# Block 0 of a two-layer token mixer: plain f32 output sums and |h|(|b1||h|+|b0|) on GpSimd

**Trace summary.** How to read it: one execution, slowest core, us unless ns; L and a number is a source line. 1 busy time by engine, 2 the same in 40 slices (tenths; PEclk the granted TensorE clock), 3 DMA queues, 4 the chain that set the end, 5 groups by cost and what they waited for, 6 DMA issues and landing times.

```text
span 1236.8 us, 19336 instructions
## 1 busy us (share of the span) xinstructions
PE 1200.6 (97%) x5234; PEld 977.6 (79%) x5234; DVE 1166.7 (94%) x1878; ACT 1169.7 (95%) x2197; POOL 1130.1 (91%) x892
## 2 busy tenths in 40 slices
PE   6977999999999999999999999999999999999998
PEld 4644888888888888888888888888888888888876
DVE  8999999999999999999999999999999999999933
ACT  6899999999999999999999999999999999999954
POOL 7889999999999999999999999999998999966664
PEclk9999999999999999999999999999999999999999
DMA  8763241233223133321412333132333221010000
GB/s 198 177 144 67 51 87 39 55 73 88 60 56 78 39 75 73 73 60 48 94 45 61 73 81 67 44 74 57 68 73 73 61 52 44 14 22 23 5 22 18
DMA packets 64774, 80.79 MB, mean 65 GB/s; under 512 B 15832, under 2 KB 42200, under 8 KB 64408
## 3 DMA queue, kind: packets, MB, share of 16 engines
q1 hardware_dynamic: 63464, 77.59, 27.1%
q0 software_dynamic: 1200, 1.97, 1.3%
HBM read 57.49 MB, written 9.98 MB: 55 GB/s over the span
## 4 chain that ended last, share of the span: by engine, by line
PE 90%; DVE 4%; ACT 2%; issue 2%; POOL 1%; DMA 0%; DVEq 0%; ACTq 0%; POOLq 0%
PE h L757 9%; PE acc L774 9%; PE acc L764 9%; PE acc L771 9%; PE acc L768 9%; PE acc L765 9%; PE h L761 9%; PE h L758 9%; PE h L759 9%; PE h L760 9%; DVE early L1262 1%; DVE early L1256 0%; DVE early L1286 0%; ACT early L1009 0%; DVE q_recip L1270 0%
## 5 line engine op out<-in xcount | busy, mean ns | idle before, releaser
L684 POOL TENSOR_TENSOR g_lo<-late,g_hi 128x512 fp32r<-128x512 f32 x255 | 343.8, 1348 | 57.9 <-ACT g_hi L1046 39.5
L674 POOL TENSOR_TENSOR g_lo<-early,g_hi 128x512 fp32r<-128x512 f32 x256 | 345.5, 1350 | 4.4 <-ACT g_hi L1023 4.4
L757 PE MATMUL h<-x_hi,w_in_hi 128*128 128x512 f32 x511 | 202.5, 396 | 19.9 <-DVE early L1286 18.9
L1294 DVE SCALAR_TENSOR_TENSOR late<-late,h 128x512 f32<-128x512 f32 x256 | 174.9, 683 | 42.2 <-ACT late L1034 40.9
L764 PE MATMUL acc<-g_hi,w_out 128*128 128x512 f32 x512 | 200.9, 392 | 0.8 <-DVE x_lo L1300 0.7
L771 PE MATMUL acc<-g_lo,w_out 128*128 128x512 f32 x512 | 199.9, 391 | 1.4 <-POOL g_lo L674 1.4
L774 PE MATMUL acc<-g_lo,w_out 128*128 128x512 f32 x512 | 199.6, 390 | 1.2 <-POOL g_lo L674 1.2
L765 PE MATMUL acc<-g_hi,w_out 128*128 128x512 f32 x512 | 199.5, 390 | 0.0
L768 PE MATMUL acc<-g_hi,w_out 128*128 128x512 f32 x512 | 199.5, 390 | 0.0
L758 PE MATMUL h<-x_lo,w_in_hi 128*128 128x512 f32 x511 | 199.1, 390 | 0.0
L759 PE MATMUL h<-x_hi,w_in_lo 128*128 128x512 f32 x511 | 199.0, 389 | 0.0
(11 more groups left out here) (114 smaller groups left out, 2415.8 us busy)
## 6 DMA issues: line engine op xcount, KB each, us to landing
mix_w<-mix_weights SPq DMA_DIRECT2D x75, 192.0 KB
mix_w<-mix_weights SPq DMA_DIRECT2D x75, 144.0 KB
x_win<-in_x SPq DMA_DIRECT2D x15, 393.0 KB, 3.1
mix_w<-mix_weights SPq DMA_DIRECT2D x60, 96.0 KB
mix_w<-mix_weights SPq DMA_DIRECT2D x60, 72.0 KB
late<-late SPq DMA_DIRECT2D x32, 128.0 KB, 2.3
out_y<-late SPq DMA_DIRECT2D x16, 256.0 KB, 2.0
x_tail_hi<-tail_hi SPq DMA_DIRECT2D x60, 64.0 KB, 2.0
```

The source lines that it names most:

```text
L674: nc.gpsimd.tensor_tensor(g1_lo[p][:, :], neg_g[p], g1_hi[p][:, :].bitcast(F32), ALU.subtract).then_inc(g1_lo_ready, 1)
L684: nc.gpsimd.tensor_tensor(g2_lo[p][:, :], gate[p], g2_hi[p][:, :].bitcast(F32), ALU.subtract).then_inc(g2_lo_ready, 1)
L757: pe.matmul(out[:, :], w_hi[:, cols], hi[:, :], start=True, stop=False)
```

**Timings so far.**

| what | value |
|---|---|
| time, median of 3 | 1240.7 us (1238.79 to 1241.12) |
| span of the profiled execution | 1236.8 us |
| TensorE busy | 1200.6 us (97%) |
| VectorE busy | 1166.7 us (94%) |
| ScalarE busy | 1169.7 us (95%) |
| GpSimd busy | 1130.1 us (91%) |
| TensorE's share of the chain that ended last | 90% |
| granted TensorE clock, by fortieths of the span | 0.9 or more of full speed |

**Computes.**

```python
# x: (2, 4096, 192) mixed causally with 7 taps, softmax weights per head -> 8192 tokens x 192
def _moe_ref(x, w_in, w_out, a, b):           # layer 1, w_in 192x2048, w_out 2048x192
    h = x @ w_in
    P = a[0] + a[1] * h + a[2] * h * h + a[3] * h * h * h
    Q = 1.0 + np.abs(b[0]) * np.abs(h) + np.abs(b[1]) * h * h
    g = P / (Q + 1e-06)
    return g @ w_out
def _moe2_ref(x, w_in, w_out):                # layer 2, same sizes
    h = x @ w_in
    g = h * np.clip(h + 3.0, 0.0, 6.0) / 6.0
    return g @ w_out
```

**Change tried.** For block 0's layer 1, g and w_out are not split: two plain f32 multiplies, one of 128 and one of 64 output rows, sum from neg_g and from the unsplit weights in their staging slots, two chunks behind the hidden product (four for the split form). Since the staging slots are read for longer, w_out2's two halves are loaded after output sum 8 and 16 of block 0, and their splits move to other chunks. The sum of the last 64 columns is then whole, so one DMA doubles it where two exchanged halves, and GpSimd's addition goes for block 0. The denominator of block 0 is made as den=|h| and slope=|b1||h|+|b0| on ScalarE, and GpSimd multiplies the two; VectorE's sign step and ScalarE's second absolute value go for block 0. ScalarE's rounding of g and GpSimd's rest of g go for block 0. The dummy multiplies go from 45 to 15.

```diff
@@
         g2_hi = [sb(f"g2_hi{i}", [P, BLOCK], F32R) for i in (0, 1)]
-        g2_lo = [sb(f"g2_lo{i}", [P, BLOCK], F32R) for i in (0, 1)]
+        g2_lo0 = sb("g2_lo0", [P, BLOCK], F32R)
+        slope = early_use("slope", [P, BLOCK])[:, :]
+        g2_lo = [g2_lo0, sb("g2_lo1", [P, BLOCK], F32R)]
         ident_r = sb("ident_r", [P, P], F32R)
@@
         den_abs = sem("den_abs")
+        slope_ready = sem("slope_ready")
+        den_product = sem("den_product")
         log_ready = sem("log_ready")
@@
 
+        PLAIN = NC
+        PLAIN_LAG = 2
         OUT1_LAG = 4
@@
         TAIL_HI = {9: ((1, 0),), 10: ((1, 1),), 13: ((1, 2),), 20: ((1, 3),)}
-        OUT_HI = {1: ((0, 0),), 3: ((0, 1),), 5: ((0, 2),), 7: ((0, 3),), 11: ((1, 0),), 15: ((1, 1),), 16: ((1, 2),), 17: ((1, 3),)}
-        OUT_LO = {2: ((0, 0),), 3: ((0, 1),), 8: ((0, 2),), 9: ((0, 3),), 13: ((1, 0),), 19: ((1, 1),), 20: ((1, 2),), 21: ((1, 3),)}
+        OUT_HI = {1: ((0, 0),), 3: ((0, 1),), 5: ((0, 2),), 7: ((0, 3),), 11: ((1, 0),), 15: ((1, 1),), 20: ((1, 2), (1, 3),)}
+        OUT_LO = {2: ((0, 0),), 3: ((0, 1),), 8: ((0, 2),), 9: ((0, 3),), 13: ((1, 0),), 16: ((1, 1),), 21: ((1, 2),), 22: ((1, 3),)}
         EXP_1, SUM_1, RECIP_1, SCALE_1 = 0, 0, 2, 4
@@
         BUSY_HEAD = (0, 0, 3, 3, 3, 3, 3, 3, 3, 3, 3, 3, 3)
-        BUSY = {2: 22, 3: 11, 4: 8, 5: 4}
+        BUSY = {2: 12, 3: 3}
 
@@
             def segment(s):
+                def stage_out2(half):
+                    sp.wait_ge(out_lo[0], 4 * half + 4)
+                    sp.wait_ge(acc1_added, NW * half + NW)
+                    sp.dma_start(w_slot(out_slot[half]), w_half(w_out2, half)).then_inc(out2_staged[half], 16)
+
                 if s == -1:
-                    for half in (0, 1):
-                        sp.wait_ge(out_lo[0], 4 * half + 4)
-                        sp.dma_start(w_slot(out_slot[half]), w_half(w_out2, half)).then_inc(out2_staged[half], 16)
+                    stage_out2(0)
                 if s == 0:
...
                     load_gen(2)
-                if is_block(s):
+                if s == 0:
+                    sp.wait_ge(x2_parts_ready, 1)
+                    sp.dma_start(x2_tail[D2:P, :], x2_tail[0:D2, :]).then_inc(x2_parts_swapped, 16)
+                elif is_block(s):
                     sp.wait_ge(x2_parts_ready, count(1, s, 1))
@@
                     load_mix_w(s + 3, slice(A_TAPS, K), mix_w_b)
+                if s == -1:
+                    stage_out2(1)
                 part = s // 2 + 2
@@
             def segment(s):
+                def den_times_slope(c):
+                    if s == -1:
+                        pool.wait_ge(slope_ready, c + 1)
+                        nc.gpsimd.tensor_tensor(den[c % 2], den[c % 2], slope, ALU.mult).then_inc(den_product, 1)
+
                 def g1_rest(c):
-                    if has1(s, c, G1_LO_LAG):
-                        p = (c - G1_LO_LAG) % 2
-                        pool.wait_ge(g1_hi_ready, count(NC, s + 1, c - G1_LO_LAG + 1))
+                    n = (s + 1) * NC + c - G1_LO_LAG
+                    if PLAIN <= n < CHUNKS:
+                        p = n % 2
+                        pool.wait_ge(g1_hi_ready, n - PLAIN + 1)
                         if has1(s, c, G1_LO_LAG + 2):
@@
                 def x2_sum(c):
-                    if c == X2_SUM and is_block(s):
-                        pool.wait_ge(x2_parts_swapped, count(32, s, 32))
+                    if c == X2_SUM and is_block(s) and s > 0:
+                        pool.wait_ge(x2_parts_swapped, count(32, s, 16))
                         nc.gpsimd.tensor_tensor(x2_tail, x2_tail, x2_swapped, ALU.add).then_inc(x2_tail_ready, 1)
@@
                 for c in range(NC):
+                    den_times_slope(c)
                     add_result(c)
@@
 
+                def layer1_out_plain(c):
+                    p = (s + 1) * NC + c - PLAIN_LAG
+                    if 0 <= p < PLAIN:
+                        if p % NW == 0:
+                            pe.wait_ge(out1_staged[p // NW], 16)
+                        pe.wait_ge(g1_ready, p + 1)
+                        w = out_slot[p // NW][:, 0:NW * D].rearrange("p (c d) -> p c d", c=NW)[:, p % NW, :]
+                        pe.matmul(acc1[0], w[:, 0:P], neg_g[p % 2], start=p == 0, stop=p == NC - 1)
+                        pe.matmul(acc1[1][0:D2, :], w[:, P:D], neg_g[p % 2], start=p == 0, stop=p == NC - 1).then_inc(acc1_added, 1)
+
                 def layer1_out(c):
-                    if has1(s, c, OUT1_LAG):
-                        p = (c - OUT1_LAG) % NC
-                        pe.wait_ge(g1_hi_ready, count(NC, s + 1, c - OUT1_LAG + 1))
-                        if p == 0 and has1(s, c, OUT1_LAG + NC):
+                    n = (s + 1) * NC + c - OUT1_LAG
+                    if PLAIN <= n < CHUNKS:
+                        p = n % NC
+                        pe.wait_ge(g1_hi_ready, n - PLAIN + 1)
+                        if p == 0:
 
                             pe.wait_ge(x2_lo_ready, count(1, s, 1))
-                        if (s == -1 or c < OUT1_LAG and s == 0) and p % 4 == 0:
+                        if n < 2 * NC and p % 4 == 0:
                             pe.wait_ge(out_lo[0], 2 * (p // 4 + 1))
...
                         if p == 0:
-                            pe.wait_ge(g1_lo_ready, count(NC, s + 1, c - OUT1_LAG + 1))
+                            pe.wait_ge(g1_lo_ready, n - PLAIN + 1)
                             second_main_lo(acc1, w_out[0], g1_lo[p % 2], p)
-                            if has1(s, c, OUT1_LAG + NC):
-                                pe.wait_ge(x2_parts_ready, count(1, s, 1))
+                            pe.wait_ge(x2_parts_ready, count(1, s, 1))
                             second_tail_hi(acc1, w_out[0], g1_hi[p % 2], p)
...
                             second_tail_hi(acc1, w_out[0], g1_hi[p % 2], p)
-                            pe.wait_ge(g1_lo_ready, count(NC, s + 1, c - OUT1_LAG + 1))
+                            pe.wait_ge(g1_lo_ready, n - PLAIN + 1)
                             second_tail_lo(acc1, w_out[0], g1_lo[p % 2], p)
@@
                     keep_busy(BUSY.get((s + 1) * NC + c, 0))
+                    layer1_out_plain(c)
                     layer1_out(c)
@@
             act.wait_ge(coef_loaded, 32)
-            act.activation(coef[:, 6:7], coef[:, 4:5], ACT.Abs).then_inc(b0_ready, 1)
+            act.activation(coef[:, 6:8], coef[:, 4:6], ACT.Abs).then_inc(b0_ready, 1)
+            act.wait_ge(b0_ready, 1)
             a3_scale, b1_scale = act.alloc_register("a3_scale"), act.alloc_register("b1_scale")
             act.reg_load(a3_scale, coef[0:1, 3:4].bitcast(mybir.dt.int32))
-            act.reg_load(b1_scale, coef[0:1, 5:6].bitcast(mybir.dt.int32))
+            act.reg_load(b1_scale, coef[0:1, 7:8].bitcast(mybir.dt.int32))
 
@@
                             act.wait_ge(newton_t, count(NC, s + 1, c - 1))
-                        act.activation(den[c % 2], h1_bank(s, c)[:, :], ACT.Abs, scale=b1_scale).then_inc(den_ready, 1)
+                        if s == -1:
+                            act.activation(den[c % 2], h1_bank(s, c)[:, :], ACT.Abs).then_inc(den_ready, 1)
+                            act.wait_ge(den_ready, c + 1)
+                            if c > 0:
+                                act.wait_ge(den_product, c)
+                            act.activation(slope, den[c % 2], ACT.Identity, bias=coef[:, 6:7],
+                                           scale=b1_scale).then_inc(slope_ready, 1)
+                        else:
+                            act.activation(den[c % 2], h1_bank(s, c)[:, :], ACT.Abs, scale=b1_scale).then_inc(den_ready, 1)
 
@@
                 def den_absolute(c, lag):
-                    if has1(s, c, lag):
-                        act.wait_ge(den_signed, count(NC, s + 1, c - lag + 1))
-                        p = (c - lag) % 2
+                    n = (s + 1) * NC + c - lag
+                    if PLAIN <= n < CHUNKS:
+                        act.wait_ge(den_signed, n - PLAIN + 1)
+                        p = n % 2
                         act.activation(den[p], den[p], ACT.Abs).then_inc(den_abs, 1)
...
                     if has1(s, c, LN_LAG):
-                        act.wait_ge(den_abs, count(NC, s + 1, c - LN_LAG + 1))
+                        n = (s + 1) * NC + c - LN_LAG
+                        if n < PLAIN:
+                            act.wait_ge(den_product, n + 1)
+                        else:
+                            act.wait_ge(den_abs, n - PLAIN + 1)
                         if has1(s, c, LN_LAG + 1):
@@
                 def g1_round(c):
-                    if has1(s, c, G1_HI_LAG):
+                    if has1(s, c, G1_HI_LAG) and (s + 1) * NC + c - G1_HI_LAG >= PLAIN:
                         p = (c - G1_HI_LAG) % 2
@@
                             act.wait_ge(x2_tail_lo_ready, count(1, s - 1, 1))
```

(21 more changed lines are left out.)

**Outcome.** Slower: a run takes 1.6% more time than it did.

The changed kernel takes 1260.4 us (1258.95 to 1261.79, 4 runs) against 1240.7 us for the kernel before: 1.0162 times as long, 95% interval 1.0147 to 1.0176.

The account below looks back on a forecast made before the run. The prediction took VectorE, ScalarE and GpSimd to bound the head, not TensorE: nine chunks saving 0.6 us each (5.4 us), plus about 1 us in block 1's head, minus stalls, about 6 us, giving 1234.5 us, range 1228 to 1241.5.

Parts of the forecast that it names:

- VectorE, ScalarE and GpSimd bind the head, so taking 12 us of steps off VectorE and 10 us off ScalarE shortens it: Head, block 0: these engines, not TensorE, bind; the change takes 12 us off VectorE and 10 us off ScalarE.
- Chunks with tap sums keep 4.1 us, the others go to 3.5: Block 0: seven chunks with tap sums win nothing at 4.1 us; nine others reach about 3.5, 5.4 us in all.
- A chunk's plain output is 1.7 us, two multiplies of 0.86: TensorE, block 0: a chunk's output takes 1.7 us as plain f32 multiplies, in place of 1.1 us.
- The rival, GpSimd in the chain to the logarithm, about 1245 us: Block 0: GpSimd's in-order product stalls ScalarE and VectorE 0.5 to 1 us a chunk; slower by over 0.2%: chance 0.11.
- The stretch in which TensorE is full keeps its length: From about 122 us TensorE runs without a gap, 90 multiplies in 20 us; the change only moves its start.

**Why the prediction was wrong.**

It forecast 1234.5 us, 6 us faster; the kernel became 19.7 us slower.

The main cause of the measured time is a wait loop. The plain output multiplies run only two chunks behind the hidden product. TensorE works in program order, so it stands before VectorE's last step (16.7 us in 9 waits), then spends 2.1 us on the two plain multiplies, and only then makes the next chunk's h, for which ScalarE, and through it GpSimd and VectorE, are waiting. One round takes 9.75 us for two chunks at full clock, 4.9 us a chunk where the kernel before took 4.1 (chunks 7 to 12). Running the plain multiplies three chunks behind, and nothing else changed, brought the kernel to 1245.9 us: 14.5 of the 20 us back by the medians, 13 us by the ratios to the kernel before that was timed beside each. With one of the two plain multiplies left out of 14 chunks, still two behind, it took 1252.9 us, which shows that the length of these multiplies was in the loop.

Point by point:

- *VectorE, ScalarE and GpSimd bind the head, so taking 12 us of steps off VectorE and 10 us off ScalarE shortens it.* This step failed. Busy shares of 95% bound the engines as the kernel before was ordered, but a new order of waits set the time: VectorE went from 9.57 to 5.15 busy us in the window from 40 to 50 us. Taking steps off an engine in a loop gives only what of them lies on the loop: with the old denominator put back, two chunks behind, the time was 1259.6 us, the same within 0.8 us.
- *Chunks with tap sums keep 4.1 us, the others go to 3.5.* The sum added TensorE's work for one chunk and never asked what TensorE waits for in between. The lag of 2 in place of 4 stood in the diff and called for walking once from VectorE's last step back to itself. The chunks from 7 to 12, at full clock, came alternately every 4.5 and 5.3 us. (The seven tap sums stand in six chunks, not seven; that moves the forecast by 0.6 us at most.)
- *A chunk's plain output is 1.7 us, two multiplies of 0.86.* Mis-sized: 0.86 us for 128 output rows and 1.00 us for 64, 1.86 us at full clock, and about 4 us at the lower clock. With five split multiplies of h at 1.37 us (not 1.1) and taps at 1.29 us, TensorE needs 4.5 us, not 4.1, and it did take 4.5 us a chunk there once the loop was gone, with either denominator. It was worth 2.6 us with the old one: 1242.0 us, and 1239.4 us when the tap sums went to GpSimd.
- *TensorE's clock* was left out. The granted clock fell to 0.66 from 25 to 35 us, where TensorE waited 5.8 us, and to 0.50 from 118 to 130 us, after a wait of 3.2 us. Enough dummy multiplies to hold it at 1.00 from 90 to 130 us gave 3.3 us back (2.0 by the ratios, 4.2 against the run with the 45 dummies of the kernel before, which by themselves gave nothing). So the clock is a small part of the loss. That it follows the loop's waits is a reading of the trace; three chunks behind, with 6.9 us of loss left, it was still 0.82 from 20 to 30 us and 0.75 from 100 to 110 us.
- *The rival, GpSimd in the chain to the logarithm, about 1245 us.* It names something real, but not the main cause. With the loop gone, the chain that ended last went through GpSimd, the product in order between weight splits and mix products, for 22.4 us between 20 and 44 us and 11.4 us between 78 and 92 us; putting the old denominator back took GpSimd out of it there, and the kernel from 1245.9 to 1242.0 us. The product in place of VectorE's and ScalarE's steps cost 3.9 us and gained nothing. With the denominator changed alone it cost 40 us, because the product stood in GpSimd's order ahead of the rest of g; behind it, 17 us. The change as a whole escaped that, since it needs no rest of g in block 0.
- *The stretch in which TensorE is full keeps its length.* This held: 90 multiplies in 20 us before and after, and chunk 25 stands 22.8 us later against 22.8 us more of span.

Taken apart: 14.5 us for the lag, 3.9 for the denominator on GpSimd, 2.6 for tap sums and plain output both on TensorE; then the time is that of the kernel before. By the ratios, which leave out that the runs' times of the kernel before differ by 1.7 us, it is 13, 4.7 and 2.6 us. The parts were taken off in this order, and another order would share them differently: with the new denominator still in, leaving out half of the plain output shortened chunks 6 to 13 by 1.9 us but the kernel by 0.6 us only (1245.3 against 1245.9 us), as GpSimd then held the chain. GpSimd's place there is read from the chain; no run moved its product within its order in the three-chunks-behind kernel.

**What to carry to other kernels.**

Where a diff lowers a lag or lets one engine wait for another's latest result, walk once round the loop that it closes, through every engine's program order, and divide by the chunks that it covers: the pitch can't be shorter, whatever the busy shares say. Work that depends on the newest result belongs behind the work that others wait for, and a lag of one chunk more is the first thing to try. An engine's step taken away is worth something only where it lies on what binds, be it such a loop or a full engine.

**What the runs showed of the hardware.**

A plain f32 multiply of 64 output rows took no less time than one of 128: 1.00 us against 0.86 us back to back, 512 columns each in the chain (0.95 and 1.01 us from start to start in the timeline), and 2.0 and 1.9 us at the lower clock. The 64-row one was followed by a multiply of another type, the 128-row one by one of its own; the profile puts 0.76 us of the weight load's idle time ahead of the 64-row multiply down to issue. Why it is longer was not tried.
